# Packing the kv products of batches 1 to 3 into the four quarters of TensorE's array

## What was changed

For units 4 to 15, k and v lie in 128 partitions, 4 tokens in each, and the last 64 tokens as a fifth in partitions 0 to 63; the unused words of k are filled with a very low number for the maximum. The kv product becomes 18 matmuls of 64 rows and 64 columns: two halves of the rows, which sum into two PSUM banks, times two heads in the column halves. VectorE adds the two banks into SBUF. The x product of a unit moves from the slot behind its kv product to the slot of the next unit's kv product, right behind it; for the last unit of a batch it stays one slot behind, by itself. Unit 7 starts a slot earlier. VectorE normalises kv and turns q after the slot's activation instead of before it.

```diff
-    UNIT_AT = {4: 3, 5: 6, 6: 9, 7: 12, 8: 15, ...
+    UNIT_AT = {4: 3, 5: 6, 6: 9, 7: 11, 8: 15, ...
+        def kv_part(r):
+            return u_bank[r][:, 5 * D:5 * D + V1]
+        def x_slot(u):
+            return UNIT_AT[u] + 4 if u % PAIRS == PAIRS - 1 else UNIT_AT[u + 1] + 3
+        def x_of(n):
+            return [u for u in UNIT_AT if x_slot(u) == n]
...
+            # load_k, load_v, for u >= PAIRS
+                        sp.dma_start(kb[i][:, 0:QJ, h, :],
+                                     src[0:MAIN].rearrange("(p j) d -> p j d", j=QJ)).then_inc(k_in[i], 16)
+                        sp.dma_start(kb[i][0:LEFT, QJ, h, :], src[MAIN:S]).then_inc(k_in[i], 16)
...
+            nc.gpsimd.memset(kb[A_HOME][:, QJ], LOWEST).then_inc(consts_ready, 1)
...
+                    # k_exp
+                    nc.scalar.activation(words[:, 0:QJ], words[:, 0:QJ], ACT.Exp).then_inc(kexp_done, 1)
+                    nc.scalar.activation(words[0:LEFT, QJ], words[0:LEFT, QJ], ACT.Exp).then_inc(kexp_done, 1)
...
+            def kv_add(u):
+                dve.wait_ge(prod_done, u + 1)
+                dve.wait_ge(x_done, x_count(u - 1))
+                if u > PAIRS:
+                    dve.wait_ge(xT_done, act_copied(u - 1))
+                nc.vector.tensor_copy(kv_whole[:], kv_part(0)).then_inc(kvpart_done, 1)
+                dve.wait_ge(kvpart_done, nth2(u))
+                nc.vector.tensor_tensor(kv_whole[:], kv_part(1), kv_whole[:], ALU.add).then_inc(kvsum_done, 1)
...
+                    # kv_product, for u >= PAIRS
+                    for j in range(J2):
+                        for r in (0, 1) if j < QJ else (0,):
+                            rows = slice(r * D, (r + 1) * D)
+                            for h in (0, 1):
+                                last = nc.tensor.matmul(kv_part(r)[h * D:(h + 1) * D], kb[i][rows, j, h, :],
+                                                        vb[i][rows, h, j, :], start=(j == 0), stop=(j == QJ - r))
...
-            pe.wait_ge(consts_ready, 7)
+            pe.wait_ge(consts_ready, 8)
...
                     if f == 0:
                         (down if g <= TILES else down_out)(g - 1, FB - 1)
-                    for u, step in working(g * FB + f):
-                        if step == 4 and 0 < f < FB:
-                            x_product(u)
...
-                    for u, step in working(g * FB + f):
-                        if step == 3 and f < FB:
-                            kv_product(u)
+                    if f < FB:
+                        for u, step in working(g * FB + f):
+                            if step == 3:
+                                kv_product(u)
+                        for u in x_of(g * FB + f):
+                            x_product(u)
                     if f >= 2:
                         (down if g < TILES else down_out)(g, f - 2)
-                    for u, step in working(g * FB + f):
-                        if step == 4 and f == FB:
-                            x_product(u)
```

More of the change, by code:

```diff
@@ L31, in build @@
     C = 4 * P
+    J2 = QJ + 1
+    W2 = J2 * 2 * D
+    VW2 = 2 * J2 * V1
+    LOWEST = -3.4e38
     G = FB // 4
@@ L41, in build @@
     STARTS = [sum(SIZES[:i]) for i in range(TILES)]
-    UNIT_AT = {4: 3, 5: 6, 6: 9, 7: 12, 8: 15, 9: 19, 10: 23, 11: 27, 12: 31, 13: 35, 14: 39, 15: 43}
+    UNIT_AT = {4: 3, 5: 6, 6: 9, 7: 11, 8: 15, 9: 19, 10: 23, 11: 27, 12: 31, 13: 35, 14: 39, 15: 43}
     LEFT_AT = 1
@@ L122, in build @@
         g_lo = sb("g_lo", [P, 2, C], F32R)
-        ubuf = sb("ubuf", [P, W + S + VW])
+        ubuf = sb("ubuf", [P, max(W2 + S + VW2, 4 * C)])
         qT = sb("qT", [P, S])
@@ L126, in build @@
         kv = sb("kv", [P, PAIRS, P])
-        k_max = sb("k_max", [SP, 2 * D])
-        k_part = k_max[:, 0:12].rearrange("p (a b) -> p a b", a=3)
-        k_top = k_max[:, 12:16]
+        kv_whole = sb("kv_whole", [P, V1])
+        k_max = sb("k_max", [P, 2 * D])
+        k_part = k_max[:, 0:16].rearrange("p (a b) -> p a b", a=4)
+        k_top = k_max[:, 16:20]
         ident = sb("ident", [P, P])
@@ L144, in build @@
         FREE = 2 * S
-        k_home = [xy[0:SP, u, FREE:FREE + W] for u in range(4)] + [ubuf[0:SP, 0:W], xy[0:SP, 0, FREE:FREE + W]]
+        k_home = [xy[0:SP, u, FREE:FREE + W] for u in range(4)] + [ubuf[:, 0:W2], xy[:, 0, FREE:FREE + W2]]
         q_home = ([flat3[:, u * MAIN:(u + 1) * MAIN] for u in range(4)]
-                  + [ubuf[:, W:W + S], xy[:, 1, FREE:FREE + S], xy[0:LEFT, 3, B * S - MAIN:B * S]])
+                  + [ubuf[:, W2:W2 + S], xy[:, 1, FREE:FREE + S], xy[0:LEFT, 3, B * S - MAIN:B * S]])
         v_home = ([flat0[0:SP, u * VW:(u + 1) * VW] for u in range(2)] + [flat2[0:SP, u * VW:(u + 1) * VW] for u in range(2)]
-                  + [ubuf[0:SP, W + S:W + S + VW], xy[0:SP, 2, FREE:FREE + VW]])
-        kb = [x.rearrange("p (j h d) -> p j h d", j=J, h=2) for x in k_home]
+                  + [ubuf[:, W2 + S:W2 + S + VW2], xy[:, 2, FREE:FREE + VW2]])
+        kb = [x.rearrange("p (j h d) -> p j h d", h=2, d=D) for x in k_home]
         qb = [x.rearrange("p (j h d) -> p j h d", j=QJ, h=2) for x in q_home[:PAIRS]]
         q2b = {i: q_home[i].rearrange("p (j d) -> p j d", d=32) for i in (A_HOME, B_HOME)}
-        vb = [x.rearrange("p (h j d) -> p h j d", h=2, j=J) for x in v_home]
+        vb = [x.rearrange("p (h j d) -> p h j d", h=2, d=V1) for x in v_home]
         def home(u):
@@ L188, in max_row @@
         def max_row(u):
-            return y_bank[0][0:SP, 0:P] if u < PAIRS else u_bank[0][0:SP, P:2 * P]
+            return y_bank[0][0:SP, 0:P] if u < PAIRS else u_bank[0][:, P:2 * P]
         def kv_sums(u):
-            return y_bank[1][:, 0:V1] if u < PAIRS else u_bank[0][:, 2 * P:2 * P + V1]
+            return y_bank[1][:, 0:V1] if u < PAIRS else kv_whole[:]
+        def kv_part(r):
+            return u_bank[r][:, 5 * D:5 * D + V1]
         def q_turned(what):
@@ L211, in build @@
         prod_done, kden_done, krec_done, kv_done = sem("prod_done"), sem("kden_done"), sem("krec_done"), sem("kv_done")
+        kvpart_done, kvsum_done = sem("kvpart_done"), sem("kvsum_done")
         qmax_done, qsub_done, qexp_done, qsum_done = sem("qmax_done"), sem("qsub_done"), sem("qexp_done"), sem("qsum_done")
@@ L291, in working, with x_made_by @@
         def working(n):
-            return [(u, n - at) for u, at in UNIT_AT.items() if 0 <= n - at <= 4]
+            return [(u, n - at) for u, at in UNIT_AT.items() if 0 <= n - at <= 3]
+        def x_slot(u):
+            return UNIT_AT[u] + 4 if u % PAIRS == PAIRS - 1 else UNIT_AT[u + 1] + 3
+        def x_of(n):
+            return [u for u in UNIT_AT if x_slot(u) == n]
+        def x_made_by(u):
+            return u - 1 if u % PAIRS == 0 else u - 2
         def at_end(u):
@@ L308, in load_k @@
                 i = home(u)
-                if u == 5:
-                    sp.wait_ge(prod_done, 1)
+                if u == 4:
+                    sp.wait_ge(consts_ready, 8)
+                elif u == 5:
+                    sp.wait_ge(b_ones, 2)
                 elif before(u) is not None:
@@ L313, in load_k @@
                 for h in (0, 1):
-                    src = k[u // PAIRS, u % PAIRS * 2 + h].rearrange("(p j) d -> p j d", j=J)
-                    sp.dma_start(kb[i][:, :, h, :], src).then_inc(k_in[i], 16)
+                    src = k[u // PAIRS, u % PAIRS * 2 + h]
+                    if u < PAIRS:
+                        sp.dma_start(kb[i][:, :, h, :], src.rearrange("(p j) d -> p j d", j=J)).then_inc(k_in[i], 16)
+                    else:
+                        sp.dma_start(kb[i][:, 0:QJ, h, :],
+                                     src[0:MAIN].rearrange("(p j) d -> p j d", j=QJ)).then_inc(k_in[i], 16)
+                        sp.dma_start(kb[i][0:LEFT, QJ, h, :], src[MAIN:S]).then_inc(k_in[i], 16)
             def load_q(u):
@@ L339, in load_v @@
                 for h in (0, 1):
-                    src = v[u // PAIRS, u % PAIRS * 2 + h].rearrange("(p j) d -> p j d", j=J)
-                    sp.dma_start(vb[i][:, h, :, 0:D], src).then_inc(v_in[i], 16)
+                    src = v[u // PAIRS, u % PAIRS * 2 + h]
+                    if u < PAIRS:
+                        sp.dma_start(vb[i][:, h, :, 0:D], src.rearrange("(p j) d -> p j d", j=J)).then_inc(v_in[i], 16)
+                    else:
+                        sp.dma_start(vb[i][:, h, 0:QJ, 0:D],
+                                     src[0:MAIN].rearrange("(p j) d -> p j d", j=QJ)).then_inc(v_in[i], 16)
+                        sp.dma_start(vb[i][0:LEFT, h, QJ, 0:D], src[MAIN:S]).then_inc(v_in[i], 16)
             def load_last():
@@ L465, in _ @@
             nc.gpsimd.memset(vb[B_HOME][:, :, :, D:V1], 1.0).then_inc(b_ones, 1)
+            nc.gpsimd.memset(kb[B_HOME][:, QJ], LOWEST).then_inc(b_ones, 1)
             for g in range(2 * TILES):
@@ L501, in k_exp @@
                 act.wait_ge(ksub_done, u + 1)
```

(83 more changed lines are left out.)

## What the kernel has to compute

```python
q_s = exp(q - max(q, -1));  q_s /= sum(q_s, -1) + 1e-9     # over the head size
k_s = exp(k - max(k, 2));   k_s /= sum(k_s, 2) + 1e-9      # over the tokens
kv = einsum('bhsd,bhse->bhde', k_s, v)
x = einsum('bhsd,bhde->bhse', q_s, kv)  # then (b, s, h*d) -> [2304, 512]
h = x @ w_in;   x = (maximum(h, 0) + log1p(exp(-abs(h)))) @ w_out
h = x @ w_in2;  out = where(h > 0, h, exp(minimum(h, 0)) - 1) @ w_out2
```

## The kernel as it stood

| what | value |
|---|---|
| median of the timed runs | 846.24 us |
| profiled execution, its own time / its span | 847.05 / 845.5 us |
| granted TensorE clock | 0.999 |
| busy: TensorE / VectorE / ScalarE / GpSimd | 837.9 / 364.9 / 351.9 / 307.5 us |
| TensorE's weight loads, busy | 716.1 us |
| TensorE's waits by the profile, in all | 2.0 us on GpSimd's `ident` at the start, 0.7 us with no releaser, 0.3 us on ScalarE's `x_hi`, 0.3 us on VectorE's `xy` |
| DMA | 36.38 MB, mean 43 GB/s |

### Profiler output for the unedited kernel

One profiled execution on the slowest core, in us unless ns is written; L12 is line 12 of the kernel. 1 busy time (PEld: TensorE's weight loads), 2 busy tenths in 40 slices (PEclk: granted clock), 3 DMA queues, 4 the chain that ended last, 5 costly groups with the idle time before them and its releaser, 6 DMA issues.

```text
span 845.5 us, 11297 instructions
## 1 busy us (share of the span) xinstructions
PE 837.9 (99%) x4346; PEld 716.1 (85%) x4346; DVE 364.9 (43%) x703; ACT 351.9 (42%) x692; POOL 307.5 (36%) x270
## 2 busy tenths in 40 slices
PE   8999999999999999999999999999999999999998
PEld 7787777777877789999998888888888888999996
DVE  5487686657766652233233223322242224223222
ACT  4867655455554444335665223222232223223222
POOL 4887723223333222223878222222222222222221
PEclk9999999999999999999999999999999999999999
DMA  9992202222011200002442000100010001001001
GB/s 191 247 240 58 43 2 43 43 43 42 19 35 33 43 1 1 1 1 75 126 128 72 0 1 1 50 0 1 1 50 0 1 1 50 0 1 38 1 1 38
DMA packets 83061, 36.38 MB, mean 43 GB/s; under 512 B 72384, under 2 KB 72640, under 8 KB 83008
## 3 DMA queue, kind: packets, MB, share of 16 engines
q1 hardware_dynamic: 81744, 35.25, 16.9%
q10 hardware_dynamic: 1264, 0.41, 0.2%
HBM read 30.93 MB, written 4.72 MB: 42 GB/s over the span
## 4 chain that ended last, share of the span: by engine, by line
PE 97%; DVE 2%; issue 1%; POOL 0%; ACT 0%; ACTq 0%; POOLq 0%; DVEq 0%
PE h L1023 30%; PE y L1058 16%; PE y L1041 16%; PE h L1028 15%; PE y L1062 8%; PE y L1045 7%; PE u L973 1%; PE h L933 1%; PE u L990 1%; PE h L1008 1%; PE u L1008 1%; PE y L982 0%; PE y L973 0%; PE y L941 0%; PE y L958 0%
## 5 line engine op out<-in xcount | busy, mean ns | idle before, releaser
L449 POOL TENSOR_TENSOR g_lo<-fold,g_hi 128x512 fp32r<-128x512 f32 (+1 forms) x159 | 187.8, 1181 | 474.3 <-DVE fold L843 282.9
L1023 PE MATMUL h<-x_hi,w_hi 128*128 128x512 f32 (+1 forms) x464 | 170.5, 367 | 0.3 <-ACT x_hi L556 0.3
L1023 PE MATMUL h<-x_hi,w_lo 128*128 128x512 f32 (+1 forms) x464 | 170.6, 368 | 0.0
L840 DVE SCALAR_TENSOR_TENSOR g_hi<-fold,h 128x512 fp32r<-128x512 f32 (+1 forms) x80 | 50.8, 635 | 267.7 <-PE y L1062 233.6
L583 ACT ACTIVATE fold<-h 128x512 f32<-128x512 f32 (+1 forms) x80 | 44.5, 557 | 260.4 <-PE h L1028 260.4
L830 DVE SCALAR_TENSOR_TENSOR g_hi<-h,fold 128x512 fp32r<-128x512 f32 (+1 forms) x78 | 49.5, 634 | 153.7 <-PE y L1045 124.0
L1028 PE MATMUL h<-x_lo,w_hi 128*128 128x512 f32 (+1 forms) x464 | 113.7, 366 | 0.0
L1023 PEld LDWEIGHTS h<-x_hi,w_hi 128*128 128x128 f32 x464 | 87.1, 188 | 12.8 <-ACT x_hi L556 0.8
L1023 PEld LDWEIGHTS h<-x_hi,w_lo 128*128 128x128 f32 x464 | 87.1, 188 | 11.5
L1028 PEld LDWEIGHTS h<-x_lo,w_hi 128*128 128x128 f32 x464 | 85.0, 188 | 10.6
L1041 PE MATMUL y<-g_hi,w_hi 128*128 128x512 f32 (+1 forms) x240 | 90.4, 376 | 0.0
(11 more groups left out here) (141 smaller groups left out, 1243.3 us busy)
## 6 DMA issues: line engine op xcount, KB each, us to landing
w_raw<-in_moe_w_in_dram SPq DMA_DIRECT2D x24, 256.0 KB, 4.2
w_raw<-in_moe_w_out_dram SPq DMA_DIRECT2D x24, 256.0 KB, 4.3
out_dram<-ubuf SPq DMA_DIRECT2D x17, 256.0 KB, 2.5
ubuf<-in_k_dram SPq DMA_DIRECT2D x20, 144.0 KB, 3.1
ubuf<-in_q_dram SPq DMA_DIRECT2D x40, 72.0 KB, 2.5
ubuf<-in_v_dram SPq DMA_DIRECT2D x20, 144.0 KB, 3.1
early<-in_moe_w_in_dram SPq DMA_DIRECT2D x8, 256.0 KB, 4.1
early<-in_moe_w_out_dram SPq DMA_DIRECT2D x8, 256.0 KB, 5.0
```

Of the source, the lines that this page charges most:

```text
L449: nc.gpsimd.tensor_tensor(g_lo[:, n % 2, 0:t], fold[:, n % 2, 0:t], g_hi[:, n % 2, 0:t].bitcast(F32), ALU.subtract).then_inc(glo_done, 1)
L840: nc.vector.scalar_tensor_tensor(out=g_hi[:, n % 2, 0:t], in0=a, scalar=-1.0, in1=h, op0=ALU.add, op1=ALU.max).then_inc(ghi_done, 1)
L1023: nc.tensor.matmul(hidden_bank(n)[:, 0:t], w(f // 4, kk)[:, f_cols(f)], x_hi[:, kk, 0:t], start=(kk == 0 and w is w_in_hi), stop=False)
```

## Timing with the edit

Change in run time: +0.43%.

The changed kernel takes 850.18 us (median of 12 runs, 849.51 to 851.56) against 846.5 us before (median of 12 runs made beside it): 1.0043 times as long, 95% interval 1.0036 to 1.0050, so 3.7 us slower. It was forecast to be about 5 us faster.

A forecast was written before the change was run, and what follows sets the result against it. The prediction took TensorE's own work to bound the kernel. Savings of 3.3 us at joints and 2.0 us in kv products gave 846.2 - 5.3 = 840.9 us, stated as 841.2 us, range 838.8 to 846.2 us.

The forecast's parts named there:

- The step that failed: In the slots changed, nothing makes TensorE wait and added VectorE and ScalarE work stays hidden; 0 us for such waits.
- unit 7's earlier start: Unit 7's earlier place may give back the 0.3 us wait for `x_hi`; an extra GpSimd fill may cost as much.
- The rival that was named: Small matmuls' records limited one by one: kv product 1.26 us, kernel about 848.0 us; chance of slower 0.12.
- The sum of TensorE's own work: TensorE's stream loses 3.3 us at joints and 2.0 us in kv products: 846.2 - 5.3 = 840.9 us.
- nine joints: X products right behind same-shape kv products each save 0.22 us return and about 0.15 us filling and emptying: 3.3 us.
- the kv product in four quarters instead of two halves: Its 36 records overlap in quarters, taking 0.65 to 0.7 us instead of 0.85: 12 x 0.17 = 2.0 us saved.

## Review

### Why the prediction was wrong

**The main cause.** The change moved VectorE's kv and q work of a unit from in front of the slot's activation to behind it. VectorE does its list in order, and the activation there waits until the second layer's product has freed its buffer (2.78 us idle in the slot of unit 11's kv product). Three x products, those of the last unit of a batch, come one slot later and need this kv and q; each left TensorE idle for about 1.85 us, 5.6 us in all. With kv and q (and the x copy that goes before them) put back in front of the activation in those three slots alone the kernel took 844.06 us instead of 850.18, and in all twelve slots 842.05 us; the kernel before took 846.4 us beside them.

The Trainium skill, "PSUM — Partial Sum Buffer", section "Engine vs sequencer instructions", says that VectorE's queue is strictly first in, first out. This case's trace agrees: for 2.78 us VectorE did nothing although the kv product behind the waiting activation was done.

**The step that failed.** The prediction said that nothing makes TensorE wait in the slots that the change touches and that the added work of VectorE and ScalarE should stay hidden, so its sum, 841.2 us, has no term for TensorE waiting on VectorE. The runs showed 5.6 us of such waits in its place. The first half of the step was read from the kernel before, whose order of work the change gave up. VectorE's load was not the point: between 60 and 310 us, where the change works, it is busy 67% of the time before and 68% after. What counted was where in its list the work stands, and what the item ahead of it waits for. The move was in the diff and was passed over. The nine other units did hide it, since their x product comes two to four slots after their kv product. A smaller term failed beside it: unit 7's earlier start was put down as a possible gain of 0.3 us; that wait, for `x_hi`, did go, but unit 7's kv product then waited 1.5 us for its exponentials.

**The rival that was named did not happen.** The prediction's way to slower, small matmuls limited one record at a time, would have made the kv product 1.26 us and the kernel about 848.0 us (its own terms add up to 846.2 + 4.9 - 3.3 = 847.8). That this lies nearer to the measured 850.18 us than the forecast is chance: the 36 records took 0.73 us alone and 0.67 us to the start of the joined x product, so about 0.02 us apart, where the 24 of before took 0.035 us each. The Trainium skill, "TensorEngine Tiling (Array Packing)", section "Key Properties", says that different tiles of the array can load weights and multiply in parallel; the trace agrees with this.

**The sum of TensorE's own work was nearly right.** At nine joints, where an x product now stands right behind the next unit's kv product, 0.37 us each was forecast; 0.15 us of that was an estimate with no row behind it. The traces give 0.39 us: the two products cost 0.73 + 0.23 and 0.65 + 0.23 us apart and 1.45 us joined. With eight joints taken out again the kernel was 2.1 us slower, while a wait of 1.2 us went at the same time. For the kv product in four quarters instead of two halves 0.17 us a unit was forecast, and 0.85 - 0.73 = 0.12 us measured. With VectorE's old order put back for all units the kernel took 842.05 us, within a microsecond of the forecast 841.2 and 4.3 us under the kernel before. The gain was there; the waits ate it and 3.7 us more.

**Where the loss lies.** From the first kv product that the change touches to the end, the traces give 849.0 - 56.60 = 792.4 us for the changed kernel and 845.5 - 57.63 = 787.9 us for the one before, 4.5 us more. TensorE's stream saves 9 x 0.5 us at the pairs and about 0.1 us at each of the three other kv products, 4.8 us, and 0.3 us of waiting for `x_hi` is gone. New waits cost 5.6 us (kv and q), 1.5 us (exponentials of unit 7, which starts one slot earlier) and 0.8 us (a low part of the weights), 7.9 us; the half clock described below costs 1.6 us in this execution and nothing in those that do not have it. That is 4.4 us of the 4.5. The 1.5 us were not settled: with the order put back everywhere 1.2 us of it stayed, and no run put unit 7 back to its old slot.

### What to carry to other kernels

When a change moves work on an engine that still has idle time, look up what the item ahead of the new place waits for: in an engine that works in order, idle time in front of a waiting item can be used only by what stands before it. Then find the consumer with the shortest distance to that work, not the typical one; here nine consumers had two to four slots and three had one, and the three set the result. Giving a consumer more distance by starting its unit earlier pays only if the unit's buffers are free that early: when two units were started one slot earlier, one buffer was still in use and the kernel took 855.49 us.

### What the hardware showed besides

TensorE's granted clock fell after an idle time as short as 1.86 us, but not each time. In the profiled execution of the changed kernel the three waits for kv are alike in length (1.85, 1.85 and 1.86 us); after the first two the clock stayed at 1.00, after the third it stood at half, 1.2 instead of 2.4 GHz, for some 3.4 us. The windows around it (stretch, length, then each engine's busy time and instructions; the column behind POOL's is the granted clock):

```profile
305.00:306.00 1.00, 0.00 (x0) 0.00 (x0) 0.93 (x3) 0.98 (x3) 0.00 (x0) 1.00 0.00 0
306.00:307.00 1.00, 0.86 (x9) 0.45 (x10) 1.00 (x4) 0.94 (x3) 0.00 (x0) 0.97 0.00 0
307.00:310.00 3.00, 3.00 (x8) 2.35 (x8) 0.42 (x1) 1.28 (x3) 0.00 (x0) 0.50 0.00 0
310.00:311.00 1.00, 1.00 (x6) 0.79 (x5) 0.00 (x0) 0.00 (x0) 0.00 (x0) 0.82 0.00 0
```

TensorE's timeline has the first matmul of the big product behind that x product, and the start of the product after it:

```profile
306.79 0.68 PE L1117 MATMUL y<-g_hi,w_hi_last 128*128 128x512 f32 x1
...
310.25 1.14 PE L1121 MATMUL y<-g_lo,w_hi_last 128*128 128x512 f32 x4
```

So the big product took 3.46 us from its first start to the next product's, where it took 1.95 us behind the joined pair one slot earlier; with the next product 0.97 instead of 0.90 us that makes 1.6 us. Executions of the changed kernel with a mean clock of 1.000 had spans of 847.7 to 848.1 us, those at 0.997 had 849.5 and 849.8 us, a difference of the same size. With the three waits removed the mean clock was 0.999 or 1.000 in every execution. Why the third wait was followed by half clock and the first two were not is open.
